# Four pieces of expert weights in a row ahead of the cluster masks, in the last pair but one

## The chip, the cores and the metric

The kernel runs on one core of a Trainium2 chip. Its engines are TensorE (PE, matrix products), VectorE (DVE), ScalarE (ACT), GpSimd (POOL) and SyncE (SP), which only issues transfers here. The metric is the device time of one execution in microseconds (us); lower is better.

## The reference

Three layers follow one another on the same 1536 tokens (2 batches of 768, width 512 = 8 heads of 64).

```
q_assign = argmax(q_n . c_n), k_assign = argmax(k_n . c_n)        # nearest of 16 centroids per head
mask     = q_assign[:, :, :, None] == k_assign[:, :, None, :]
scores   = where(mask, q k^T / sqrt(64), -1e9)
x        = softmax(scores) v                                       # clustered attention
h = relu(x @ w_in);  x2 = (s * h * h + b) @ w_out                  # dense layer, 2048 hidden
e = argmax(x2 @ w_gate);  out = gate * relu(x2 @ w1[e]) @ w2[e]    # one of 8 experts, 1024 hidden
```

## The kernel before

Products of float32 are made from a leading part (fp32r, the tensor cast) and the rest (tensor minus its cast). Weights are therefore split into two parts before use. The kernel has three blocks of code one after the other, attention, the dense layer and the experts, and all engines meet at the boundary of two blocks.

Attention works on 8 pairs of heads (NPAIR = 8, pairs 0 to 7). Pairs 0, 1, 6 and 7 are written out, pairs 2 to 5 are a loop over two pairs at a time. In each pair TensorE turns the probabilities of one head and multiplies them with v while it computes the scores of the next head: in the second half of pair p the scores of the first head of pair p + 1. Two PSUM tiles (work_ps) are used in turn. VectorE moves the scores out (L484, "clip"), ScalarE takes the exponential (L359), VectorE and ScalarE move out the turned probabilities.

The mask is made of 16 extra rows of the operands: a one-hot table of clusters (onehot_t) is copied into q2, and a scaled and shifted form of it into k2. In the first half of pair p VectorE computes the table for pair p + 1 in seven steps (L460 to L477, called clusters; its step count is oh_step). For the first head POOL then writes the two masks (first_masks, L281 and L284), counted by masked0, and the first scores of that head on TensorE wait for them. ScalarE writes those of the second head.

Beside that POOL splits weights of the experts for later use. Five pieces of 128 x 1024 per pair (EARLY = 5) are loaded by SP into w_raw, split by POOL into w_parts (split_piece: a cast at L295, then a subtraction at L298) and stored by SP in the DRAM tensor w_split. There are two buffers of each kind. SP's order is: store piece n (after split_lo counts it), then load piece n + 2 into the buffer which that split has freed. After the last pair SP loads slices 0 and 1 of the dense weights into the same two buffers, POOL splits these two as well, and SP issues slices 2 and 3 as the splits end. Then comes the boundary.

The order on each engine is that of the code. POOL's order within a pair is in pair (L308 on): first_masks stands ahead of the third piece (j = 2), behind tables, and the copies for pair p + 2 (copy_parts) stand ahead of and behind the fifth. In pairs 6 and 7 there is no pair p + 2, so tables and copy_parts fall away.

Of the kernel before, what the change touches and what calls it, by code (L numbers as in the profile page):

```python
# [19 lines left out]
NPAIR = B * H // 2  # L20
PIECE, EARLY = 1024, 5
# [16 lines left out]
def attention(nc, consts, q, k, v, centroids, w1, w2, w_split, stage, w_parts, staged, w_in_out, xT):  # L38
# [3 lines left out]
    with ctx:  # L42
# [176 lines left out]
        def _(pool):  # L219
# [17 lines left out]
            def own_instruction():  # L237

                pool.sem_inc(waits_passed, 1)

            def tables(p, i):
                pool.wait_ge(c_tables, 5)
                if later(p, 1):
                    pool.wait_ge(logits_ready, p)
                    own_instruction()
                cols = slice(0, 32) if isinstance(i, int) and i == 0 else bass.ds(32 * i, 32)
                for r, (t1, t2) in enumerate(((n_hh, n_l0), (c_hl, c_hh))):
                    out = pair_c1[:].rearrange("p r c -> p (r c)")[:, 320 * r:320 * r + 320]
                    out = out.rearrange("p (e c) -> p e c", e=2)[:, :, 0:C]
                    pool.tensor_copy(out, t1[:, cols].rearrange("p (e c) -> p e c", e=2)).then_inc(pair_c, 1)  # L250
                    out = pair_c2[:].rearrange("p r c -> p (r c)")[:, 320 * r:320 * r + 320]
                    out = out.rearrange("p (e c) -> p e c", e=2)[:, :, 0:C]
                    for e in range(2):
                        pool.tensor_copy(out[HI[e], e, :], t2[HI[e], cols].rearrange("p (e c) -> p e c", e=2)[:, e, :]) \
                            .then_inc(pair_c, 1)
                        pool.wait_ge(pair_c, 6 * p + 3 * r + 2 + e)
                        own_instruction()

            def copy_parts(p, b, x):

                for e in range(2):
                    pool.wait_ge(act_parts, 4 * p + 2 * x + e + 1)
                    own_instruction()
                    if x == 0:
                        pool.tensor_copy(q2[b][e][HI[e], :], q1[b][e][HI[e], :]).then_inc(copied, 1)
                    else:
                        pool.tensor_copy(k1[b][e][LO[e], :], k1[b][e][HI[e], :]).then_inc(copied, 1)
                    pool.wait_ge(copied, 4 * p + 2 * x + e + (-1 if later(p, 1) else 1))
                    own_instruction()

            def split(p, b, i, j):

                split_piece(EARLY * p + j, (b + j) % 2, EARLY * i + (EARLY * b + j) // 2, 1)

            def first_masks(p, b):

                pool.wait_ge(split_lo, EARLY * (p - 1) + 2)
                own_instruction()
                pool.wait_ge(oh_step, 7 * p + 7)
                own_instruction()  # L280
                pool.tensor_copy(q2[b][0][MASK[0], :], onehot_t[0:C, :]).then_inc(masked0, 1)  # L281
                pool.wait_ge(masked0, 2 * p + 1)
                own_instruction()
                pool.tensor_scalar(k2[b][0][MASK[0], :], onehot_t[64:64 + C, :], -FAR, FAR, ALU.mult, ALU.add) \  # L284
                    .then_inc(masked0, 1)
                pool.wait_ge(masked0, 2 * p + 2)
                own_instruction()
# [20 lines left out]
            def pair(p, b, i, u):  # L308
                ahead = not (isinstance(p, int) and p + 2 >= NPAIR)
                for j in range(EARLY):  # L310
                    if j == 2 and ahead:
                        tables(p + 2, i + 1)
                    if j == 2 and not (isinstance(p, int) and p + 1 >= NPAIR):
                        first_masks(p + 1, 1 - b)
                    if j == 4 and ahead:
                        pool.wait_ge(split_lo, EARLY * p + 4)
                        own_instruction()
                        copy_parts(p + 2, b, 0)
                    split(p, b, i, j)
                if ahead:  # L320
                    pool.wait_ge(split_lo, EARLY * p + EARLY)
                    own_instruction()
                    copy_parts(p + 2, b, 1)
                return u

            main_loop(pool, pair)
            for f in range(2):
                split_piece(EARLY * NPAIR + f, f, EARLY * NPAIR // 2, 2)
# [1180 lines left out]
```

## Time and profile before

| | us |
|---|---|
| median of 3 runs | 872.93 (869.79 to 872.97) |
| profiled execution | 871.1 |
| span of its trace | 869.3 |

| engine | busy us | share |
|---|---|---|
| PE | 788.7 | 91% |
| DVE | 417.6 | 48% |
| ACT | 358.2 | 41% |
| POOL | 341.7 | 39% |

The trace starts at 0 with the first instruction. Attention fills it up to about 322 us, the dense layer runs from 334 to 625, the experts from there to the end. A row of the timeline gives start, duration, engine, line and operation, the tensor written and those read, and in brackets how long the engine stood idle before it and what released it. DVE_READ_ACCUMULATOR and register steps belong to the instruction before them.

### The profile page before, as it was taken

Reading aid. Unit: us, or ns where it says so; the run is one execution under the profiler, and the core shown is the slowest. Engines: PE = TensorE matmul, PEld = TensorE weight load, DVE = VectorE, ACT = ScalarE, POOL = GpSimd, SP = SyncE. Lnnn points to the kernel's source line nnn. Section 1 sums busy time; section 2 is a strip of 40 time slices with the busy share of each in tenths; the row PEclk is TensorE's granted clock in tenths of the full one; section 3 lists DMA queues with packets and bytes.
Section 4 is the critical chain, followed back from the end, with each engine's and each line's share of the span. In section 5 each row is a group of like instructions: output and inputs, shape, how many; then the busy total and the mean of one; then the engine's idle time right before and its main releaser. Section 6 shows DMA issues by size and latency. Waiting matters only on the chain. (4 is left out here: it accounts for less than half of the span.)

```text
span 869.3 us, 13167 instructions
## 1 busy us (share of the span) xinstructions
PE 788.7 (91%) x3962; PEld 603.6 (69%) x3963; DVE 417.6 (48%) x728; ACT 358.2 (41%) x616; POOL 341.7 (39%) x369
## 2 busy tenths in 40 slices
PE   4599998999989975999999999999859979999995
PEld 3566565666656634888788878888748757787774
DVE  4667787777877645554534453433342111121120
ACT  4566767667666734443422223222103212223221
POOL 5446647575574643000166666650044000000043
PEclk9599999999999997999999999999859999999998
DMA  8319586695854783330276768878776999500992
GB/s 195 146 47 329 186 274 230 212 311 211 288 204 177 291 290 106 114 97 25 97 262 222 248 235 273 280 243 363 265 280 172 426 433 431 216 0 0 430 402 85
DMA packets 79211, 197.71 MB, mean 227 GB/s; under 512 B 31551, under 2 KB 41791, under 8 KB 72002
## 3 DMA queue, kind: packets, MB, share of 16 engines
q1 hardware_dynamic: 73986, 121.71, 41.9%
q0 software_dynamic: 5184, 75.50, 22.0%
q8 instruction: 20, 0.33, 0.2%
q14 instruction: 21, 0.17, 0.1%
HBM read 123.78 MB, written 74.45 MB: 228 GB/s over the span
## 5 line engine op out<-in xcount | busy, mean ns | idle before, releaser
L359 ACT ACTIVATE probs<-probs,low 128x768 f32<-128x768 f32 x96 | 90.0, 937 | 72.0 <-DVE probs L484 71.4
L633 PEld LDWEIGHTS probs_turned_ps<-identity,probs 128*128 128x128 f32 x576 | 66.1, 142 | 76.3 <-issue 29.3
L969 PE MATMUL h_ps<-x_hi,ring 128*128 128x512 f32 x336 | 113.1, 397 | 0.0
L633 PE MATMUL probs_turned_ps<-identity,probs 128*128 128x128 f32 x576 | 100.5, 285 | 13.1 <-DVE probs_t L491 8.6
L484 DVE TENSOR_SCALAR_CACHE_REDUCE probs<-work_ps 128x768 f32<-128x768 f32 x96 | 91.3, 951 | 43.0 <-PE work_ps L568 41.1
L887 ACT ACTIVATE act_f<-act_f,scale_bias 128x512 f32<-128x512 f32 x48 | 39.2, 817 | 171.7 <-DVE act_f L941 171.6
L568 PE MATMUL work_ps<-k,q 128*128 128x384 f32 (+1 forms) x384 | 95.3, 374 | 10.8 <-DVE q L446 6.2
L298 POOL TENSOR_TENSOR w_parts<-w_raw,w_parts 128x1024 fp32r<-128x1024 f32 x42 | 99.6, 2371 | 7.7 <-POOL w_parts L295 7.7
L1336 DVE TENSOR_TENSOR in_place<-ht_ps,h_hi 128x512 fp32r<-128x512 f32 x32 | 22.1, 692 | 152.0 <-ACT h_hi L1223 152.0
L1405 PE MATMUL h_ps<-ring,xg_hi 128*128 x256 | 85.1, 414 | 6.3 <-DMA ring<-w_split 3.7
L792 POOL CAST ring<-attn_t 128x512 fp32r<-128x512 f32 x48 | 32.8, 683 | 144.3 <-DMA attn_t<-in_moe_w_dram 144.2
L1421 PE MATMUL y_ps<-ring,h_hi 128*128 x256 | 83.2, 406 | 3.5 <-DMA ring<-w_split 3.5
L939 DVE TENSOR_SCALAR act_f<-h_ps 128x512 f32<-128x512 f32 x48 | 33.1, 690 | 109.6 <-PE h_ps L969 109.6
L568 PE MATMUL output_ps<-probs_t,v_raw 128*64 128x384 f32 x384 | 83.1, 511 | 0.0
L981 PE MATMUL x_ps<-ring 128*128 128x512 f32 x324 | 78.5, 391 | 0.0
L568 PEld LDWEIGHTS work_ps<-k,q 128*128 128x128 f32 (+1 forms) x384 | 66.3, 199 | 15.5 <-DVE q L446 8.3
L969 PEld LDWEIGHTS h_ps<-x_hi,ring 128*128 128x128 f32 x336 | 63.1, 188 | 14.7
L981 PEld LDWEIGHTS x_ps<-ring 128*128 128x128 f32 x324 | 60.8, 188 | 13.7
L334 ACT ACTIVATE probs_t<-probs_turned_ps 128x384 f32<-128x384 f32 x120 | 56.5, 478 | 27.8 <-PE probs_turned_ps L633 27.3
L1181 POOL DMA_DIRECT2D ring<-w_split x12 | 6.4, 537 | 155.4 <-PE h_ps L1405 81.7
L794 POOL TENSOR_TENSOR attn_t<-attn_t,ring 128x512 f32<-128x512 f32 x48 | 64.8, 1351 | 3.8
L969 PE MATMUL h_ps<-x_lo,ring 128*128 128x512 f32 x168 | 66.3, 395 | 0.0
(190 smaller groups left out, 1310.9 us busy)
## 6 DMA issues: line engine op xcount, KB each, us to landing
ring<-w_split POOLq DMA_DIRECT2D x16, 4096.0 KB, 18.8
w_split<-w_parts SPq DMA_DIRECT2D x40, 1024.0 KB, 5.3
w_raw<-in_moe_w_dram SPq DMA_DIRECT2D x40, 512.0 KB, 6.2
attn_t<-in_moe_w_dram SPq DMA_DIRECT2D x48, 256.0 KB, 3.1
w_split<-ring SPq DMA_DIRECT2D x48, 256.0 KB, 2.1
w_split<-attn_t SPq DMA_DIRECT2D x48, 256.0 KB, 2.5
w_raw<-in_moe_w_in_dram SPq DMA_DIRECT2D x16, 256.0 KB, 2.7
w_raw<-in_moe_w_out_dram SPq DMA_DIRECT2D x16, 256.0 KB, 3.1
```

Of the source, the lines that this page charges most:

```text
L298: pool.tensor_tensor(w_parts[x][:, 1, :], w_raw[x], w_parts[x][:, 0, :].bitcast(F32), ALU.subtract) \
L334: return act.activation(out, in_, ACT.Copy, scale=scale)
L359: act.activation(probs[e][:, t, :], probs[e][:, t, :], ACT.Exp, bias=low[e][:, t:t + 1], scale=-1.0, accum_out=sums[e][:, t:t + 1]).then_i ...
L484: dve.tensor_scalar(two(probs[e][:, t, :]), tile, -FLOOR, None, ALU.min, ALU.min, accum_out=low[e][:, t:t + 1]).then_inc(s_done, 1)
L568: return pe.matmul(out, lhsT, rhs, start=start, stop=stop)
L633: op = pe.transpose(pt[c][:, P * t:P * t + P], probs[e][:, 3 * c + t, P * block_no:P * block_no + P], identity[:])
L794: pool.tensor_tensor(w2_raw[:, m % 4, :], w2_raw[:, m % 4, :], w2_hi[:, m % 4, :].bitcast(F32), ALU.subtract).then_inc(w2_lo_done, 1)
L887: act.activation(act_f[:, f % 3, :], act_f[:, f % 3, :], ACT.Identity, bias=scale[:, 1:2], scale=scale[:, 0:1]).then_inc(act_done, 1)
L969: op = pe.matmul(h_ps[f % 2][:], weights(f, z)[:, 0, cols], x[:, a, :], start=a == 0 and (z, x) == (0, x_hi), stop=a == KD - 1 and z == 1)
L981: op = pe.matmul(x2_ps[k][:], x[f % 3][:, rows], weights(f, z)[:, 1, :], start=f == 0 and (x, z) == (act_hi, 0), stop=f == NF - 1 and x is ...
L1405: op = pe.matmul(h_ps[half][:], part[x][:, a, :], ring[:, bass.ds(base + at + w, 512)], start=a == 0 and (w, part) == (0, x_hi), stop=a == ...
L1421: op = pe.matmul(y_ps[x][:], part[f // 4][:, f % 4, :], ring[:, bass.ds(base + at + w, DM)], start=f == 0 and (w, part) == (0, h_hi), stop ...
```

## The change

In pair 6 (NPAIR - 2) first_masks moves from ahead of the third piece to ahead of the fifth, and its wait for the splits counts two more. In all other pairs its place is what it was; pair 7 makes no masks.

```diff
+            def held_back(p):
+
+                if isinstance(p, int) and p >= NPAIR - 2:
+                    return EARLY - 1 if p == NPAIR - 2 else None
+                return 2
+
-            def first_masks(p, b):
+            def first_masks(p, b, j):
 
-                pool.wait_ge(split_lo, EARLY * (p - 1) + 2)
+                pool.wait_ge(split_lo, EARLY * (p - 1) + j)
...
                 for j in range(EARLY):
                     if j == 2 and ahead:
                         tables(p + 2, i + 1)
-                    if j == 2 and not (isinstance(p, int) and p + 1 >= NPAIR):
-                        first_masks(p + 1, 1 - b)
+                    if j == held_back(p):
+                        first_masks(p + 1, 1 - b, j)
```

POOL in pair 6 before, from its second piece to its fourth; w_in and w_stored are the counts of the loads and stores of a buffer, q2_10 and k2_10 take the masks of pair 7's first head.

```order
L295 CAST w_parts1<-w_raw 128x1024 [waits w_in1,w_stored1]
L298 TENSOR_TENSOR w_parts1<-w_raw,w_parts1 128x1024 [waits split_hi]
L281 CAST q2_10<-onehot_t 16x768 [waits split_lo,oh_step]
L284 TENSOR_SCALAR k2_10<-onehot_t 16x768 [waits masked0]
L295 CAST w_parts0<-w_raw 128x1024 [waits masked0,w_in0,w_stored0]
L298 TENSOR_TENSOR w_parts0<-w_raw,w_parts0 128x1024 [waits split_hi]
L295 CAST w_parts1<-w_raw 128x1024 [waits w_in1,w_stored1]
L298 TENSOR_TENSOR w_parts1<-w_raw,w_parts1 128x1024 [waits split_hi]
```

POOL at the same place with the change, from the second piece to the masks:

```order
L301 CAST w_parts1<-w_raw 128x1024 [waits w_in1,w_stored1]
L304 TENSOR_TENSOR w_parts1<-w_raw,w_parts1 128x1024 [waits split_hi]
L301 CAST w_parts0<-w_raw 128x1024 [waits w_in0,w_stored0]
L304 TENSOR_TENSOR w_parts0<-w_raw,w_parts0 128x1024 [waits split_hi]
L301 CAST w_parts1<-w_raw 128x1024 [waits w_in1,w_stored1]
L304 TENSOR_TENSOR w_parts1<-w_raw,w_parts1 128x1024 [waits split_hi]
L287 CAST q2_10<-onehot_t 16x768 [waits split_lo,oh_step]
L290 TENSOR_SCALAR k2_10<-onehot_t 16x768 [waits masked0]
```

The two mask instructions (q2_10, k2_10) have moved behind two pairs of cast and subtraction, those of the third and fourth piece; the rest of POOL's rows are in their old order.

TensorE at the start of the second half of pair 6 before, where the masks are first needed:

```order
L568 MATMUL output_ps0<-probs_t0,v_raw0 64x384 [waits pt_odd,pt_even]
L568 MATMUL output_ps0<-probs_t1,v_raw0 64x384
L633 MATMUL probs_turned_ps0<-identity,probs1 128x128 [waits pt_even,exp_done]
L633 MATMUL probs_turned_ps0<-identity,probs1 128x128 x2
L568 MATMUL work_ps1<-k1_10,q1_10 128x384 [waits masked0,s_done]
L568 MATMUL work_ps1<-k2_10,q2_10 128x384
```

And with the change:

```order
L574 MATMUL output_ps0<-probs_t0,v_raw0 64x384 [waits pt_odd,pt_even]
L574 MATMUL output_ps0<-probs_t1,v_raw0 64x384
L639 MATMUL probs_turned_ps0<-identity,probs1 128x128 [waits pt_even,exp_done]
L639 MATMUL probs_turned_ps0<-identity,probs1 128x128 x2
L574 MATMUL work_ps1<-k1_10,q1_10 128x384 [waits masked0,s_done]
L574 MATMUL work_ps1<-k2_10,q2_10 128x384
```

Nothing has moved on TensorE (lines are 6 further down in the changed file); its first scores of pair 7 wait for masked0, which POOL now counts behind its fourth piece.

## Rows read from the trace of the kernel before

**Rows 1.** Timeline of all engines at the boundary: start, us, engine, instruction, [idle before].

```profile
320.56 1.14 DVE L511 TENSOR_TENSOR attn_t<-output_ps,recip_rows 64x384 f32<-64x384 f32 x2 [1.05 <-PE output_ps L568]
...
330.12 2.34 POOL L298 TENSOR_TENSOR w_parts<-w_raw,w_parts 128x1024 fp32r<-128x1024 f32 x1 [0.18 <-POOL w_parts L295]
...
332.90 0.51 SPq L716 DMA_DIRECT2D w_raw<-in_moe_w_out_dram  x1
...
333.96 2.19 ACT L862 ACTIVATE x_hi<-attn_t 128x512 fp32r<-128x512 f32 x4 [14.84 <-PEq L42]
...
335.37 0.79 PE L969 MATMUL h_ps<-x_hi,w_parts 128*128 128x512 f32 x1 [14.84 <-DVE x_lo L909]
```

**Rows 2.** Timeline of POOL in pairs 6 and 7.

```profile
263.60 2.39 POOL L298 TENSOR_TENSOR w_parts<-w_raw,w_parts 128x1024 fp32r<-128x1024 f32 x1 [0.18 <-POOL w_parts L295]
...
276.52 0.82 POOL L281 CAST q<-onehot_t 16x768 fp32r<-16x768 f32 x1 [10.54 <-DVE onehot_t L477]
...
277.54 0.83 POOL L284 TENSOR_SCALAR k<-onehot_t 16x768 fp32r<-16x768 f32 x1 [0.20 <-POOL q L281]
...
278.73 1.04 POOL L295 CAST w_parts<-w_raw 128x1024 fp32r<-128x1024 f32 x1 [0.36 <-POOL k L284]
...
282.26 1.04 POOL L295 CAST w_parts<-w_raw 128x1024 fp32r<-128x1024 f32 x1
...
290.04 1.04 POOL L295 CAST w_parts<-w_raw 128x1024 fp32r<-128x1024 f32 x1 [4.18 <-DMA w_raw<-in_moe_w_dram]
...
293.71 1.04 POOL L295 CAST w_parts<-w_raw 128x1024 fp32r<-128x1024 f32 x1
...
314.72 1.04 POOL L295 CAST w_parts<-w_raw 128x1024 fp32r<-128x1024 f32 x1 [1.25 <-DMA w_raw<-in_moe_w_dram]
```

**Rows 3.** Timeline of SP: issues of the loads of pieces 3, 4 and 5.

```profile
262.68 0.43 SPq L177 DMA_DIRECT2D w_raw<-in_moe_w_dram  x1
...
266.40 0.43 SPq L177 DMA_DIRECT2D w_raw<-in_moe_w_dram  x1
...
282.73 0.43 SPq L179 DMA_DIRECT2D w_raw<-in_moe_w_dram  x1
```

**Rows 4.** DMA issues at 262.68, 266.40, 282.73, 286.27, 294.05: KB, us to landing.

```profile
w_raw<-in_moe_w_dram SPq DMA_DIRECT2D x1, 512.0 KB, 6.2
...
w_raw<-in_moe_w_dram SPq DMA_DIRECT2D x1, 512.0 KB, 7.4
...
w_raw<-in_moe_w_dram SPq DMA_DIRECT2D x1, 512.0 KB, 7.1
...
w_raw<-in_moe_w_dram SPq DMA_DIRECT2D x1, 512.0 KB, 7.2
...
w_raw<-in_moe_w_dram SPq DMA_DIRECT2D x1, 512.0 KB, 5.8
```

**Rows 5.** Timelines of VectorE (cluster chain) and TensorE (pair 7's first scores) in pair 6.

```profile
270.22 0.56 DVE L466 TENSOR_TENSOR is_max<-logits,log_max 128x384 f32<-128x384 f32 x1
...
271.82 0.55 DVE L468 TENSOR_TENSOR is_max<-is_max,first 128x384 f32<-128x384 f32 x1
...
274.79 0.55 DVE L472 TENSOR_TENSOR onehot<-first,best 128x384 f32<-128x384 f32 x1
...
275.38 0.98 DVE L477 STREAM_TRANSPOSE onehot_t<-onehot 128x768 f32<-128x768 f32 x1
...
279.84 0.96 PE L568 MATMUL work_ps<-k,q 128*128 128x384 f32 x4
```

**Rows 6.** Timeline of POOL and VectorE where steps of both overlap.

```profile
20.61 0.82 POOL L265 CAST q<-q 64x768 fp32r<-64x768 f32 x1 [5.60 <-ACT q L334]
...
20.66 1.18 DVE L466 TENSOR_TENSOR is_max<-logits,log_max 128x384 f32<-128x384 f32 x1
...
264.91 1.10 DVE L497 TENSOR_SCALAR sums_eps<-sums 128x6 f32<-128x6 f32 x1
```

**Rows 7.** Stretches: length, busy us (x instructions) by engine, PEclk, DMA share, GB/s.

```profile
325.00:325.50 0.50, 0.00 (x0) 0.00 (x0) 0.00 (x0) 0.00 (x0) 0.10 (x1) 0.68 1.18 330
...
338.50:339.00 0.50, 0.50 (x3) 0.43 (x2) 0.00 (x0) 0.50 (x1) 0.00 (x0) 0.67 0.00 0
```

## The prediction

> **What bounds the kernel now.** I read the page's slices first: TensorE is busy in nearly all of them. An edit that only moves GpSimd work can pay only where TensorE stands still, so I looked for its longest gap ahead of the last stage. The timeline of all engines around it shows VectorE's last normalizing steps released by attention's last matmul at 320.56 and over at 320.56 + 1.14 = 321.70, and TensorE's next matmul at 335.37 after 14.84 us of nothing [rows 1]. In between only POOL and SP are at work: POOL splits two pieces of dense weights, the second until 330.12 + 2.34 = 332.46, SP issues the loads that wait for it until 332.90 + 0.51 = 333.41, and at 333.96, 0.55 us later, all engines go on together (the boundary of two blocks) [rows 1]. So POOL's chain of pieces sets the start of the dense stage, and attention itself would allow it at 321.70 + 0.55 = 322.25. Up to 11.7 us lie there.
>
> Why is POOL late? Its own timeline shows its longest wait at 276.52: 10.54 us, from the end of the second piece of pair 6 (263.60 + 2.39 = 265.99) until the one-hot table is made [rows 2]. The data of the third piece were in SBUF long before: its load was issued at 262.68 and landed 6.2 us later, at 268.9 [rows 3, 4]. From piece five on POOL waits for transfers (4.18 us at 290.04), since the load of piece n+2 is issued only when piece n is split and stored; two buffers go round [rows 2]. So the chain runs at the pace of its transfers, and a start that is earlier is kept to its end.
>
> **The change part by part.** No instruction is added or removed; in pair 6 alone the two mask instructions stand behind the fourth piece instead of the second. Pair 7 had none and has none; earlier pairs are as they were. Counting pair 6's pieces 1 to 5 and pair 7's 6 to 10:
>
> Piece 3 now starts when its load has landed. Piece 5 started at 290.04, 0.2 us after its load (282.73 + 7.1 = 289.83) [rows 2 to 4], so piece 3 starts at 268.9 + 0.2 = 269.1. A piece takes 3.6 us (278.73 to 282.26 is 3.53 with the next one back to back) [rows 2]: it ends at 272.7. Piece 4: load issued at 266.40, landing 7.4 us later at 273.8 [rows 3, 4], so 274.0 to 277.6.
>
> The masks: the one-hot transpose ends at 275.38 + 0.98 = 276.36 [rows 5], so they no longer wait for it but for POOL. From 276.52 to the end of the second is 277.54 + 0.83 = 278.37, 1.85 us [rows 2]; behind piece 4 with some 0.35 us for the semaphore they run from 277.95 to 279.8, 1.4 us later than now. TensorE needs them for the first scores of pair 7, at 279.84 [rows 5]: the cover is used up almost exactly. I cost this at 0 to 0.5 us of TensorE, and the last matmul moves from about 320.5 to at most 321, which is still not what the stage waits for.
>
> Piece 5: SP issues its load 0.4 us after piece 3, at 273.1, and now sooner than before. With the 7.1 us that this load took it lands at 280.2; POOL is free at 279.8 + 0.36 = 280.2; start 280.4 in place of 290.04, 9.6 us earlier. Piece 6: load at 278.0, landing after 5.8 to 7.2 us (7.2 is the load that started piece 6 before, 5.8 the next one behind it) [rows 4]: 283.8 to 285.2, POOL free at 284.0. It starts between 284.0 and 285.4 in place of 293.71: 8.3 to 9.7 us earlier. Behind it the same transfers follow at the same distances (10 us for two pieces: 293.71 to 314.72 for pieces 6 to 10 is four pieces in 21.0 us) [rows 2]. I take 9.3 us for the whole chain, nearer to piece 5's figure since even the later bound assumes the slower landing. SP's queue has nothing else that moves: its stores and loads keep their order, and the v load for pair 7, issued right behind piece 4's load, is ahead of all that is now issued earlier. The boundary then falls at 333.96 - 9.3 = 324.7, still 2.4 us behind what attention allows (322.25), so the chain stays the bound and the 11.7 us are not all had.
>
> **VectorE and POOL side by side** is the price I am least sure of. At 20.66 VectorE's comparison of two SBUF tensors took 1.18 us, where the same step at 270.22 takes 0.56; POOL's cast had begun at 20.61 and ended at 21.43, about when the last 0.56 us of it began [rows 5, 6]. A tiny step of 6 columns took 1.10 us at 264.91 and ended with POOL's subtraction (265.99) [rows 2, 6]. So such steps stand still until POOL's instruction is over. The moved pieces now lie over this chain: piece 3's subtraction would start at 270.3 and piece 4's at 275.2, and the steps come at 270.22 and 274.79, with one more between them [rows 5]. If VectorE is first by a hair, POOL waits 0.5 us; if POOL is first, VectorE waits up to 2.4 us (the subtraction, 2.39) [rows 2], and with it the scores' eviction behind it and the one-hot table. One such loss moves the masks from 279.8 to about 281.0 and TensorE by 1 to 2.5 us; attention ends by 324.2, and the boundary can still be at 324.7 to 324.8. So the first loss is nearly free, a second is not. The sum keeps 0 for it, the range takes 3 us.
>
> The Trainium skill (SBUF — State Buffer, Who interferes with whom) says the pair of ports that the two engines share is an exclusive lock that whoever issues first keeps for its whole instruction, and that a VectorE instruction with two SBUF inputs contends with a GpSimd one that reads SBUF. By that rule, the row at 20.66 agrees, each of the three steps could wait; the third rival below prices the same from rows.
>
> **The clock.** The granted clock was full until within 325.00 to 325.50 (mean 0.68), while TensorE's last matmul had ended at about 320.5, and rose within 338.50 to 339.00 (0.67), with matmuls from 335.37 on [rows 1, 7]. So the first 3.5 us of the dense stage ran at 1.2 GHz, which costs half of it, 1.7 us, against 2.4 GHz. With the gap shortened from 14.8 to about 5 us this is either paid as now or, partly or wholly, not: 0 to 1.7 us of further gain. I keep 0 in the sum, since a gap of 5 us is still longer than the 4.7 us after which it fell here.
>
> **The sum.** Everything behind the boundary is released by TensorE or counts from the boundary, so I carry the shift to the end: the profiled execution took 871.1 us, 1.8 of it outside its span of 869.3. 871.1 - 9.3 = 861.8. The median of the runs is 872.93, which would give 863.6. I state 862.2, between the two and nearer the profiled one.
>
> **The rivals.** (1) As above, 8.3 to 10.3 us gained: 860.8 to 864.6 by either base. Chance 0.52. (2) The clock stays up, or the chain gains all of 9.7 and more: 9.3 + 1.7 = 11.0, or 860.1 from 871.1, at best 11.7 + 1.7 = 13.4, 857.7. For it: the gap shrinks to a third. Against it: 5 us is not short. Chance 0.25. (3) VectorE loses the race more than once in pair 6, and again at its tiny step of the next head, where piece 5 now runs: TensorE loses 3 to 6 us, attention ends at 324.7 to 327.7, and the boundary is 0.55 behind: 325.3 to 328.3, a gain of 5.7 to 8.7. 862.4 to 865.4 from the profiled run, to 867.2 from the median. Against it: outside the three steps VectorE's work in that stretch reads PSUM, and the order of who is first is a matter of 0.1 us each time. Chance 0.14. (4) The start is won but a later stage takes it back, because a weight ring or a transfer there has a time of its own: within 0.5%, 870. Nothing in the order speaks for it. Chance 0.06. (5) Slower: the masks hang on piece 4's load now, and every microsecond by which that landing is late stops TensorE. It decides once attention's end is later than the present boundary allows, that is by 333.96 - 322.25 = 11.7 us, and is measurable 4.4 us beyond, which needs this load to take 16 us longer than its 7.4. At 17 us the time is 871.1 + 5.3 = 876.4. No load here came near it. Chance 0.03.
>
> **How the numbers follow.** 0.5% of 872.93 is 4.4 us, about what a measurement of this kernel can tell from no change. Cases 1 to 3 are all faster by more than this: 0.91. Case 4 is the same: 0.06. Case 5 is slower: 0.03. The range of 858.5 to 866.0 holds case 1 and most of 2 and 3, some 0.85 together; its low end is the clock kept with most of the cap, its high end two lost races on the higher base.
>
> **What would show it.** POOL's wait before the mask cast falls from 10.54 to under 1 us; piece 3's cast is near 269.1, piece 5's near 280.4, piece 6's near 284.5. The boundary is near 324.7, with POOL and SP last before it. TensorE's scores wait less than 1 us for the masks. VectorE's steps at 270 and 275 keep 0.56 us or show the stretching. The dense stage from its first matmul to the end keeps its length, but for the clock at its start. It would be wrong if TensorE's end of attention moved past 324, or if the pieces behind piece 6 came at other distances than 10 us for two.

## The result

| | before | after |
|---|---|---|
| median of 5 runs each, same chip | 872.93 (869.79 to 873.42) | 863.37 (861.67 to 865.16) |
| profiled execution | 871.1 | 861.67 |
| span of its trace | 869.3 | 859.9 |

The ratio is 0.990, with a 95% interval of 0.9883 to 0.9916: the change makes the kernel 9.6 us faster. 862.2 was forecast, with a range of 858.5 to 866.0.

To compare traces I count from one step just ahead of the change, VectorE's transpose of pair 6's logits: 267.61 in the trace of before, 268.02 in that of after. I call this the mark.

```profile
267.61 0.98 DVE L460 STREAM_TRANSPOSE logits<-work_ps 128x768 f32<-128x768 f32 x1 [0.19 <-PE work_ps L568]
```

```profile
268.02 0.98 DVE L466 STREAM_TRANSPOSE logits<-work_ps 128x768 f32<-128x768 f32 x1 [0.20 <-PE work_ps L574]
```

| us | before | after | difference |
|---|---|---|---|
| start to the mark | 267.61 | 268.02 | +0.41 |
| mark to attention's last matmul | 52.92 | 53.91 | +0.99 |
| mark to the boundary (ScalarE's x_hi) | 66.35 | 56.96 | -9.39 |
| boundary to first dense matmul | 1.41 | 1.41 | 0 |
| first dense matmul to VectorE's l_max (end of the dense layer) | 290.16 | 289.50 | -0.66 |
| routing: l_max to the experts' first matmul | 20.40 | 20.40 | 0 |
| experts, to the end | 223.37 | 223.61 | +0.24 |

All lines but the second add up to the span: 0.41 - 9.39 - 0.66 + 0.24 = -9.40. The second is not in that sum, since the boundary didn't wait for it.

POOL's timeline of after answers to [rows 2] (start, duration, line, operation, in brackets the idle time and its releaser):

```profile
269.76 1.04 POOL L301 CAST w_parts<-w_raw 128x1024 fp32r<-128x1024 f32 x1 [3.36 <-DMA w_raw<-in_moe_w_dram]
270.98 2.46 POOL L304 TENSOR_TENSOR w_parts<-w_raw,w_parts 128x1024 fp32r<-128x1024 f32 x1 [0.18 <-POOL w_parts L301]
274.68 1.04 POOL L301 CAST w_parts<-w_raw 128x1024 fp32r<-128x1024 f32 x1 [1.24 <-DMA w_raw<-in_moe_w_dram]
275.90 2.47 POOL L304 TENSOR_TENSOR w_parts<-w_raw,w_parts 128x1024 fp32r<-128x1024 f32 x1 [0.18 <-POOL w_parts L301]
278.64 0.82 POOL L287 CAST q<-onehot_t 16x768 fp32r<-16x768 f32 x1 [0.26 <-POOL w_parts L304]
279.65 0.82 POOL L290 TENSOR_SCALAR k<-onehot_t 16x768 fp32r<-16x768 f32 x1 [0.20 <-POOL q L287]
280.83 1.04 POOL L301 CAST w_parts<-w_raw 128x1024 fp32r<-128x1024 f32 x1 [0.36 <-POOL k L290]
...
284.82 1.04 POOL L301 CAST w_parts<-w_raw 128x1024 fp32r<-128x1024 f32 x1 [0.39 <-DMA w_raw<-in_moe_w_dram]
...
305.70 1.04 POOL L301 CAST w_parts<-w_raw 128x1024 fp32r<-128x1024 f32 x1 [1.47 <-DMA w_raw<-in_moe_w_dram]
...
316.39 1.04 POOL L301 CAST w_parts<-w_raw 128x1024 fp32r<-128x1024 f32 x1 [7.08 <-DMA w_raw<-in_moe_w_out_dram]
...
321.13 2.35 POOL L304 TENSOR_TENSOR w_parts<-w_raw,w_parts 128x1024 fp32r<-128x1024 f32 x1 [0.18 <-POOL w_parts L301]
```

The wait of 10.54 us ahead of the mask cast is 0.26 us now, and it ends with POOL's own subtraction. Less 0.41, piece 3 starts at 269.35 (forecast 269.1), piece 4 at 274.27 (274.0), the masks are done at 280.06 (279.8), piece 5 starts at 280.42 (280.4) and piece 6 at 284.41 (284.0 to 285.4). From there to piece 10 at 305.70 it is 20.88 us for four pieces, 21.0 before.

The boundary, as in [rows 1], from the timelines of VectorE, SP's queue (SPq), ScalarE and TensorE in turn:

```profile
321.97 1.15 DVE L517 TENSOR_TENSOR attn_t<-output_ps,recip_rows 64x384 f32<-64x384 f32 x2 [1.05 <-PE output_ps L574]
```

```profile
323.93 0.51 SPq L722 DMA_DIRECT2D w_raw<-in_moe_w_out_dram  x1
```

```profile
324.98 1.15 ACT L868 ACTIVATE x_hi<-attn_t 128x512 fp32r<-128x512 f32 x2 [4.46 <-PEq L42]
```

```profile
320.25 1.68 PE L574 MATMUL output_ps<-probs_t,v_raw 128*64 128x384 f32 x8
326.39 0.80 PE L975 MATMUL h_ps<-x_hi,w_parts 128*128 128x512 f32 x1 [4.46 <-DVE x_lo L915]
```

VectorE is through at 323.12, SP's queue at 324.44; 0.54 us later all go on. The chain of pieces is still last, 1.3 us behind attention. TensorE's gap of 14.84 us is 4.46 us.

VectorE's steps of the one-hot table, as in [rows 5, 6], and last the tiny step of 6 columns behind them:

```profile
270.63 0.57 DVE L472 TENSOR_TENSOR is_max<-logits,log_max 128x384 f32<-128x384 f32 x1
...
272.23 1.62 DVE L474 TENSOR_TENSOR is_max<-is_max,first 128x384 f32<-128x384 f32 x1
...
275.23 0.90 DVE L478 TENSOR_TENSOR onehot<-first,best 128x384 f32<-128x384 f32 x1
...
282.95 1.52 DVE L503 TENSOR_SCALAR sums_eps<-sums 128x6 f32<-128x6 f32 x1
```

Three of them are stretched: 0.55 to 1.62, 0.55 to 0.90, and the tiny one at L503, 0.16 before at this place, to 1.52. The first began at 272.23 while POOL's subtraction ran until 270.98 + 2.46 = 273.44, and ended 0.41 us behind it. The second began beside POOL's cast (until 275.72) and also ended 0.41 us behind it; the tiny one ended with the subtraction of piece 5, at 284.47 and 284.44. The scores of pair 7 then start at 280.62 (280.21 on the time scale of before, where it was 279.84), so 0.37 us late, and behind the tiny step TensorE waits once more, for ScalarE:

```profile
280.62 0.94 PE L574 MATMUL work_ps<-k,q 128*128 128x384 f32 x4
...
287.93 0.55 PE L639 MATMUL probs_turned_ps<-identity,probs 128*128 128x128 f32 x3 [0.48 <-ACT probs_t L340]
```

The clock, as in [rows 7] (behind the stretch its length, then the busy times of PE, its weight loads, DVE, ACT and POOL, TensorE's granted clock, the share of the DMA engines and GB/s):

```profile
326.00:326.50 0.50, 0.11 (x1) 0.11 (x1) 0.50 (x2) 0.50 (x2) 0.50 (x2) 0.50 0.55 201
326.50:329.00 2.50, 2.50 (x6) 2.02 (x7) 2.50 (x4) 1.62 (x3) 0.69 (x1) 0.50 0.16 7
329.00:329.50 0.50, 0.50 (x3) 0.36 (x3) 0.46 (x1) 0.03 (x1) 0.00 (x0) 0.59 0.07 4
```

It fell all the same, at 326.0, and rose within the last of these stretches: the mean of 0.59 puts it at 329.4. So the dense stage ran at 1.2 GHz from its first matmul at 326.39 for some 3.0 us (3.5 before).

### The profile page after: what moved, and what is told of

It is laid out like the page before. It is cut to its first block and busy times, and to the rows that moved or that the text cites. A ratio compares the mean times of both kernels' runs of the same rounds, so it can differ in the third digit from the quotient of the medians.

```text
span 859.9 us, 13167 instructions
## 1 busy us (share of the span) xinstructions
PE 789.1 (92%) x3962; PEld 603.9 (70%) x3963; DVE 423.0 (49%) x728; ACT 358.1 (42%) x616; POOL 340.8 (40%) x369
```

## The experiments

Diffs are against the changed kernel, unless it is said otherwise. Lines of a kernel with added code are a few further down. "Boundary" is counted from the mark.

### The masks one piece later, not two

```diff
-                    return EARLY - 1 if p == NPAIR - 2 else None
+                    return 3 if p == NPAIR - 2 else None
```

> The change done halfway: in pair 6 the masks stand ahead of the fourth piece, so only the third piece is moved ahead of them. Theory A (the gain is the start of the chain of transfers, each piece's load being released by the split two pieces before it): piece 3 starts near 269.5, piece 4 behind the masks near 278.7 to 279 in place of 282.3, piece 5 near 282.4 (its load was issued early, POOL is what it waits for), piece 6 by its own load near 289, 4.6 us earlier than in the kernel before, and since the last piece (the tenth) is of piece 6's parity, the boundary comes 4.5 to 5 us earlier than before: span 864.5, time 866 to 868. Theory B (each piece that is moved into the waiting time is worth its own 3.6 us, whatever the transfers do): 3.6 us, 869.3. Theory C (the masks' place is all that counts): no gain, 873.

868.02 us (867.34 to 869.86, 10 runs), before 873.16 in 13 runs: ratio 0.9947 (0.9931 to 0.9963), about half of the gain. Boundary 61.04, 5.31 earlier than before. POOL's timeline:

```profile
267.65 1.04 POOL L301 CAST w_parts<-w_raw 128x1024 fp32r<-128x1024 f32 x1 [3.40 <-DMA w_raw<-in_moe_w_dram]
...
274.85 0.82 POOL L287 CAST q<-onehot_t 16x768 fp32r<-16x768 f32 x1 [3.53 <-DVE onehot_t L483]
...
277.06 1.04 POOL L301 CAST w_parts<-w_raw 128x1024 fp32r<-128x1024 f32 x1 [0.36 <-POOL k L290]
...
280.60 1.04 POOL L301 CAST w_parts<-w_raw 128x1024 fp32r<-128x1024 f32 x1
...
288.05 1.04 POOL L301 CAST w_parts<-w_raw 128x1024 fp32r<-128x1024 f32 x1 [3.85 <-DMA w_raw<-in_moe_w_dram]
```

POOL waits 3.53 us for the one-hot table again. From the mark (265.89 here) pieces 4, 5, 6 start at 11.17, 14.71 and 22.16; before, pieces 3, 4, 5 started at 11.12, 14.65 and 22.43. So the chain is the old one, one piece ahead, and one piece is worth about 5 us. The gain is the place of the masks in the chain.

### The masks still later, behind piece 5

```diff
-                    return EARLY - 1 if p == NPAIR - 2 else None
+                    return None
...
+                if isinstance(p, int) and p == NPAIR - 2:
+                    first_masks(p + 1, 1 - b, EARLY)
```

> One piece further than the change: in pair 6 the masks stand behind the fifth piece. Theory A: the chain gains at most 0.6 us more (piece 5 no longer waits for the masks), but the masks are done only near 286, so TensorE stands still some 5.5 us before pair 7's first scores, attention ends near 328.5, and the boundary, held by attention, comes near 329: span 864, a gain of only 5 us over the kernel before. Rival (TensorE's wait is absorbed, as POOL's chain is the bound): the span is 859 to 860 as with the change.

867.56 us in one run, before 873.16 in 13 runs. Boundary 63.16, attention's last matmul 61.67 from the mark (266.81 here), 8.75 later than before. TensorE's timeline and the clock:

```profile
278.73 0.55 PE L641 MATMUL probs_turned_ps<-identity,probs 128*128 128x128 f32 x3
284.49 1.62 PE L576 MATMUL work_ps<-k,q 128*128 128x384 f32 x4 [5.21 <-POOL k L290]
...
288.71 1.63 PE L576 MATMUL work_ps<-k,q 128*128 128x384 f32 x4
```

```profile
282.00:283.00 1.00, 0.00 (x0) 0.00 (x0) 0.00 (x0) 0.00 (x0) 0.74 (x2) 1.00 0.65 262
283.00:284.00 1.00, 0.00 (x0) 0.00 (x0) 0.00 (x0) 0.00 (x0) 0.80 (x2) 0.76 0.96 393
...
290.00:291.00 1.00, 1.00 (x7) 0.59 (x7) 0.62 (x1) 0.00 (x0) 1.00 (x1) 0.83 1.12 385
```

TensorE waits 5.21 us for the masks. In this wait its clock falls to 1.2 GHz, between 283 and 284, and the groups of four matmuls take 1.62 us in place of 0.96 until about 290. The stretch of slow clock is some 5.8 us, half of it lost, which with the wait makes 8.1 of the 8.75 us. The rest comes late in pair 7, where the tiny step is stretched once more (1.99 us at 318.15) and TensorE waits 0.47 us behind it. The boundary is now VectorE's, 0.31 us behind its last step (329.66, 329.97). So of the places tried, ahead of piece 5 is the last good one, and here the wait cost more than its own length.

### Pieces 3 to 5 of pair 6 without reads of SBUF

```diff
+                blind = isinstance(n, int) and n in range(EARLY * (NPAIR - 2) + 2, EARLY * (NPAIR - 1))
...
+                if blind:
+                    pool.memset(w_parts[x][:, 0, :].bitcast(F32), 0.0).then_inc(split_hi, 1)
...
+                    pool.memset(w_parts[x][:].rearrange("p z c -> p (z c)").bitcast(F32), 0.0).then_inc(split_lo, 1)
+                    return
```

> Pieces 3, 4 and 5 of pair 6 are not split: POOL fills both parts with zeros by memset (which reads nothing) in place of cast and subtraction, so these three pieces' weights are left out; loads and stores are as in the changed kernel. Theory A with the shared port: VectorE's second and third chain steps, 1.62 and 0.90 us in the changed kernel, are back at 0.55, its small step of six columns at 282.95, 1.52 us there, is at 0.16, and TensorE's attention ends 0.7 to 1.0 us earlier; the boundary stays with POOL's chain, so it moves by less than 0.7 us and the span stays within 859 to 861. Rival (the us that TensorE loses in pair 6 stand in the result one for one): the span falls by the full 1.0 us beyond what the chain itself moves. Rival (the steps were not stretched by POOL): 1.62 and 0.90 remain.

VectorE's steps that answer to those at 272.23, 275.23 and 282.95 of after:

```profile
272.28 0.56 DVE L481 TENSOR_TENSOR is_max<-is_max,first 128x384 f32<-128x384 f32 x1
...
275.25 0.55 DVE L485 TENSOR_TENSOR onehot<-first,best 128x384 f32<-128x384 f32 x1
...
282.65 0.48 DVE L510 TENSOR_SCALAR sums_eps<-sums 128x6 f32<-128x6 f32 x1
```

The stretching of the first two is gone and most of the third's; attention's last matmul is 52.91 from the mark, as before. So TensorE's lost 1.0 us comes from POOL's splits in pair 6. The memsets are also shorter, and the masks done 0.7 us earlier, so this run alone does not say what part the late masks have and what part the stretched steps. The timeline of the changed kernel does: its scores of pair 7 are 0.37 us late behind the masks, and the lag grows to 1.00 us at the wait of 0.48 us behind the tiny step. The run with the load put forward in the kernel before, below, has that step stretched alone. The boundary is at 56.02 and the time 861.8 us (one run): the memsets are shorter than the splits, so the chain itself is some 0.9 us earlier, and none of this comes from TensorE.

### The first dense load ahead of the last store

```diff
+                    if isinstance(p, int) and p == NPAIR - 1 and j == EARLY - 1:
+                        sp.wait_ge(split_lo, EARLY * NPAIR - 1)
+                        load_dense(sp, w_in_out, stage, 0, w_in)
...
-            for f in range(4):
+            for f in range(1, 4):
```

The new lines stand in SP's loop of stores, ahead of the last store. The load of slice 0 was issued behind that store, so behind the end of piece 10's split, though its buffer was free one piece earlier. POOL's wait of 7.08 us at 316.39 stands behind it.

> The changed kernel with one more edit: SP issues the load of dense slice 0 as soon as pair 7's fourth piece is split, ahead of its wait for the fifth, in place of behind the fifth's store. Theory A: slice 0 is split from about 311 in place of 316.4, slice 1 from about 315.9, SP is through at 320.5, and now attention's own end (VectorE at 323.1) holds the boundary at 323.1 + 0.55 = 323.7: 1.3 us earlier than in the changed kernel, though POOL's chain is 3.5 us earlier. With TensorE's gap then 3.2 us in place of 4.5 the clock may stay at its full level at the start of the dense layer, 1.4 us more at best. So 860.6 to 862 beside 863.4. Rival (POOL's chain is still all): 3.5 us, 859.9 even at the low clock, with the boundary at 321.5.

862.83 us (861.86 to 863.37, 4 runs) with a ratio of 0.9881 (0.985 to 0.9912), not told apart from the change. The dense pieces start at 311.00 and 315.91, which from the mark is 5.1 and 3.7 us earlier, but the boundary only 1.43 earlier (55.53):

```profile
321.77 1.14 DVE L520 TENSOR_TENSOR attn_t<-output_ps,recip_rows 64x384 f32<-64x384 f32 x2 [1.05 <-PE output_ps L577]
```

```profile
323.22 1.15 ACT L871 ACTIVATE x_hi<-attn_t 128x512 fp32r<-128x512 f32 x2 [2.90 <-PEq L42]
```

It stands 0.31 us behind VectorE: that is attention's floor, the earliest boundary that attention's own end allows. The clock fell nevertheless, though TensorE's gap was only 2.90 us: at 325.55, when the dense matmuls had been running since 324.63, and for 3.4 us. It also fell early at the dense layer's end (windows there; l_max is at 617.37):

```profile
608.00:609.00 1.00, 0.80 (x8) 0.83 (x8) 0.19 (x2) 0.09 (x1) 0.00 (x0) 0.93 0.47 197
609.00:610.00 1.00, 1.00 (x6) 1.00 (x7) 0.56 (x1) 0.00 (x0) 0.00 (x0) 0.50 1.08 459
...
611.00:617.00 6.00, 5.81 (x29) 5.71 (x28) 1.53 (x3) 0.00 (x0) 0.00 (x0) 0.50 0.76 259
```

From the last product of the dense layer to l_max it is 11.4 us here, against 9.3 in after; the 2.1 us are more than the boundary gave.

### The same edit in the kernel before

```diff
+                    if isinstance(p, int) and p == NPAIR - 1 and j == EARLY - 1:
+                        sp.wait_ge(split_lo, EARLY * NPAIR - 1)
+                        load_dense(sp, w_in_out, stage, 0, w_in)
```

(against the kernel before, with the loop from 1 as above)

> The kernel before with SP's load of dense slice 0 issued as soon as pair 7's fourth piece is split, and nothing else changed. Theory A: slice 0 is split from about 320.2 in place of 325.4, slice 1 by its own load from about 325.3 in place of 328.9, so the boundary comes 3.5 us earlier, at 330.5, and the whole amount is had since attention's floor (322.3) is far: 869.4 beside 872.9. Together with the change the two edits would give 9.4 + 3.5 = 12.9 if nothing stood in the way; by the floor they give 10.7 to 12.1.

868.35 us (866.96 to 870.62, 6 runs), before 871.73 in 9 runs: ratio 0.9958 (0.9935 to 0.998). Boundary 62.16, 4.19 earlier than before. The same edit is worth 4.2 us at the boundary where the chain is far behind attention, and 1.4 where it is 1.3 behind.

This trace also shows the tiny step stretched by itself. From the mark to this step TensorE starts each group of scores where it did before, within 0.01 us. Then come, on VectorE, POOL and TensorE:

```profile
310.70 1.99 DVE L500 TENSOR_SCALAR sums_eps<-sums 128x6 f32<-128x6 f32 x1
```

```profile
310.31 2.35 POOL L301 TENSOR_TENSOR w_parts<-w_raw,w_parts 128x1024 fp32r<-128x1024 f32 x1 [0.18 <-POOL w_parts L298]
```

```profile
313.42 0.55 PE L636 MATMUL probs_turned_ps<-identity,probs 128*128 128x128 f32 x3 [0.47 <-DVE probs_t L494]
```

The step ends 0.03 us behind POOL's subtraction, and attention ends at 53.60 from the mark, 0.68 later than before. With the masks ahead of piece 4 the same step took 2.18 us, and attention ended 0.87 late. There the stretched comparison of the one-hot table (1.64 us) had cost TensorE nothing.

### The dense slices without their low parts

```diff
+                if isinstance(n, int) and n >= EARLY * NPAIR:
+                    pool.memset(w_parts[x][:, 1, 0:32].bitcast(F32), 0.0).then_inc(split_lo, 1)
+                    return
```

> The changed kernel without the subtraction of dense slices 0 and 1 on POOL (a memset of 32 columns counts in its place, so the low parts of these two slices are left out). POOL's chain ends 3.5 to 4.5 us earlier. Theory A (attention's own end is a floor at 323.7 on the changed kernel's time): the boundary moves by 1.3 us only, to about 323.7, span 858.6 at the low clock and down to 857.2 with the clock kept. Rival (no floor, the chain is all): 3.5 us or more, boundary at 321, span 856.4 or less.

862.86 us in one run. Two subtractions of 2.36 us go, the boundary moves by 1.54 (55.42), and again stands 0.32 us behind VectorE's last step (323.35, 323.67). Another way of shortening the chain ends at the same floor.

### The masks on ScalarE

```diff
-                    return EARLY - 1 if p == NPAIR - 2 else None
+                    return None
...
+                        if isinstance(p, int) and p == NPAIR - 2 and e == 0 and step in (7, 8):
+                            masks(p + 1, nb, 0, step - 7)
```

> In pair 6 ScalarE writes the two masks of pair 7's first head (in its free stretches behind the fourth and fifth exponential of that half), and POOL splits all five pieces in a row. Theory A: masks are done near 279.5, so TensorE does not wait for them, but the steps of VectorE that POOL stretches remain; POOL's piece 5 starts when its load has landed, near 279.9 in place of 280.8, so the boundary is 0.3 to 0.9 us earlier than in the changed kernel: 862.5 to 863.4. Rival (the masks on ScalarE push out its other work): TensorE waits for ScalarE at the turned probabilities, attention ends later than 323.7, 864 or more.

862.94 us (861.81 to 864.74, 4 runs), ratio 0.9896 (0.9865 to 0.9927), boundary 57.20, attention's end 54.01: the same as the change. Piece 5 starts 0.9 us earlier (11.90 from the mark against 12.81), but piece 10 does not (37.91 against 37.68). So the 2 us that POOL spends on the masks fall into time in which it would otherwise wait for transfers, and the place in the queue was all that cost.

That attention ends at the same time is chance. The tiny step is not stretched behind piece 5 here (0.16 us), but ScalarE, with the first mask ahead of its copy, keeps TensorE waiting, as the rival had it:

```profile
277.82 0.55 PE L641 MATMUL probs_turned_ps<-identity,probs 128*128 128x128 f32 x3 [0.69 <-ACT probs_t L340]
```

### The changed kernel again

No edit.

> The changed kernel, unaltered, once more, on the same chip as the next three. In the profiles so far the stretch from the dense layer's last product to the routing takes between 8.8 us (clock falls late) and 11.4 us (clock falls early), and the first matmuls of the dense layer run slow for 2.8 to 4.9 us, without any edit to either. Theory A (what differs from run to run in these places is when the clock falls, not the kernel): this profile has the same boundary, 56.9 us behind VectorE's logits transpose of pair 6 (within 0.7), and the same sum of dense layer and tail within 289 to 293, wherever the clock falls; the times spread by 2 to 4 us again: median 862 to 865. Rival (the change itself set the shorter tail of 9.3 us that its first profile shows): tail within 0.3 us of 9.3 again.

864.78 us (863.92 to 865.56, 4 runs), before 872.9 in 7 runs: ratio 0.9905 (0.9873 to 0.9936). The boundary is at 57.16 and attention's end at 54.01, within 0.2 us of the first trace. (The run with TensorE kept at work, below, has the same code up to attention's end, and its boundary is at 57.75, so the spread of the chain is nearer 0.8 us.) The clock's term repeats less well:

```profile
326.00:327.00 1.00, 0.00 (x0) 0.00 (x0) 0.72 (x2) 1.00 (x3) 1.00 (x6) 0.71 1.05 347
327.00:332.00 5.00, 4.97 (x12) 3.91 (x13) 3.10 (x4) 2.81 (x4) 0.82 (x2) 0.50 0.24 48
332.00:333.00 1.00, 1.00 (x4) 0.81 (x3) 0.45 (x1) 0.00 (x0) 0.00 (x0) 0.50 0.87 310
333.00:334.00 1.00, 1.00 (x5) 0.77 (x5) 0.97 (x3) 0.00 (x0) 0.00 (x0) 0.87 0.08 16
```

From the first dense matmul at 327.03 the clock is low for some 6.2 us, where the first trace had 3.0, and the time to the last dense product is 281.60 us, not 280.22. The end of the layer takes 10.3 us, not 9.3. Together with 0.65 us in the experts this makes 3.1 of the 3.7 us by which this span is longer.

### TensorE kept at work through the gap

```diff
+            pe.wait_ge(recip_copied, 2 * NPAIR)
+            for t in range(20):
+                pe.transpose(w[0][:, 0, 0:P], identity[:], identity[:])
```

A turning is a transpose of the identity matrix into a PSUM tile that nobody reads.

> The changed kernel with 20 turnings of the identity matrix on TensorE behind attention's last product, into a free PSUM tile that nobody reads: 2.7 us of work in the gap of 4.5 us. Theory A: the boundary stays near 325.0, the granted clock stays at 2.4 GHz through the gap, the first matmuls of the dense layer run at 0.22 us each at once instead of 0.42 for 2.8 us, so 1.4 us less: span 858.5, time 862.0 beside 863.4. Rival (the matmuls of the gap don't keep the clock up): no difference. Rival (the dense layer's start is held by something else, as the casts and loads of its first weights): the clock stays up but the span falls by less than 0.7 us.

860.91 us (859.53 to 861.83, 4 runs), ratio 0.9863 (0.9832 to 0.9894), whose interval overlaps with that of the change. The boundary is at 57.75, 0.8 later than in after: piece 10 starts 0.45 us later, and SP's last issue took 0.85 us in place of 0.51. The clock stays up over the boundary:

```profile
325.00:327.00 2.00, 1.45 (x6) 1.04 (x7) 2.00 (x4) 2.00 (x4) 1.34 (x3) 1.00 0.39 110
```

From the first dense matmul to the last dense product it is 278.85 us, in after 280.22: 1.4 us, about half of the slow 3.0. But the clock fell earlier at the layer's end, and that took 11.4 us in place of 9.3.

### Load first and TensorE kept at work

```diff
+                    if isinstance(p, int) and p == NPAIR - 1 and j == EARLY - 1:
+                        sp.wait_ge(split_lo, EARLY * NPAIR - 1)
+                        load_dense(sp, w_in_out, stage, 0, w_in)
...
-            for f in range(4):
+            for f in range(1, 4):
...
+            pe.wait_ge(recip_copied, 2 * NPAIR)
+            for t in range(8):
+                pe.transpose(w[0][:, 0, 0:P], identity[:], identity[:])
```

> Both edits at the boundary: SP's load of dense slice 0 ahead of the fifth store, and 8 turnings of the identity matrix (1.1 us) behind attention's last product. Theory A: boundary at attention's own end, 1.3 to 1.4 us ahead of the changed kernel's; clock kept, first dense matmuls at 0.22 us each, dense layer to its last product in 278.9 us in place of 280.2; so 2.7 us less than the changed kernel on the same chip, less or more 2 us by when the clock falls in the tail. Rival (gap now too short for the clock to fall anyway, the turnings add nothing): same as the load edit alone, 861 to 863.

860.12 us (858.1 to 861.36, 4 runs), ratio 0.9858 (0.9826 to 0.989); the changed kernel had 864.78 on this chip beside it. Span 856.3; the boundary is at 56.20, again 0.32 us behind VectorE. That is 0.7 later than with the load alone, since the tiny step is stretched twice (1.50 and 1.46 us) and attention ends at 54.71. The dense part up to its last product takes 278.83 us at full clock, its end 8.8. It is the fastest version by its median, and beats both kernels; the interval of the run with twenty turnings overlaps with its own.

### TensorE kept at work in the routing too, and everything together

```diff
+            def keep(n):
+                for t in range(n):
+                    pe.transpose(ht_ps[0][:, 0, :], identity[:], identity[:])
+
+            keep(12)
...
+            keep(26)
```

(20 turnings at the boundary, 19 at the end of the dense layer, 62 in the routing)

> The changed kernel with 20 turnings of the identity matrix in the gap at the boundary, 19 between the turnings and logits behind the dense layer, and 62 in TensorE's waits of the routing, all into PSUM that nobody reads. Theory A: the clock stays at 2.4 GHz from attention to the experts: dense 278.9, tail 9.0 or a little less, routing's three groups of products half as long (2.5, 2.7 and 2.8 us to 1.3 to 1.5 each), first expert product 4.2 in place of 6.0 us: 1.4 + 0.3 to 2.4 + 3.5 + 1.8 = 7 to 9 us less than the changed kernel: 855 to 857. Rival (a turning that is still running when the data come delays them, at 0.14 us each): less than 4 us gained.

861.75 us (860.16 to 862.76, 4 runs), ratio 0.9876 (0.9844 to 0.9908). The routing took 18.12 us in place of 20.40, the experts 225.03 in place of 223.61. That takes back more than half. TensorE's waits there for transfers into the ring of expert weights are 8.5 us, in after 7.0. But in the traces with the routing as it was these waits run from 4.9 to 8.2 us, and the experts took 223.1 to 224.2, so the waits as the cause are likely and not shown. The 20 turnings didn't hold the clock this time; it fell at 327.55, 1.5 us after the first dense matmul, for 3.4 us.

The last kernel has this, the load first, the masks on ScalarE and 8 turnings at the boundary.

> Everything together: the changed kernel with the masks of pair 7's first head on ScalarE, the load of dense slice 0 first, 8 turnings at the boundary, and the turnings in tail and routing. Theory A: the warm routing's time less 1.3 us by attention's floor, and up to 0.5 us by TensorE's wait for the masks that falls away: 853 to 856. Rival (once the boundary is held by attention, ScalarE's extra masks cost TensorE): no better than the warm routing alone.

862.47 us, in four executions from 856.32 to 867.05, ratio 0.9857 (0.9796 to 0.9918): no conclusion about the sum of the edits. What its trace (one of the two long executions, 867.05) does show is a lost race. VectorE's steps, and POOL's subtractions beside them:

```profile
270.36 2.74 DVE L477 TENSOR_TENSOR is_max<-logits,log_max 128x384 f32<-128x384 f32 x1
...
275.94 2.39 DVE L483 TENSOR_TENSOR onehot<-first,best 128x384 f32<-128x384 f32 x1
```

```profile
270.33 2.37 POOL L307 TENSOR_TENSOR w_parts<-w_raw,w_parts 128x1024 fp32r<-128x1024 f32 x1 [0.18 <-POOL w_parts L304]
...
275.53 2.38 POOL L307 TENSOR_TENSOR w_parts<-w_raw,w_parts 128x1024 fp32r<-128x1024 f32 x1 [0.18 <-POOL w_parts L304]
```

POOL begins 0.03 us ahead, VectorE's 0.56 us become 2.74; 0.41 us ahead, and they become 2.39. The one-hot table is 2.5 us later than in after, ScalarE waits for it with the first mask (1.96 us), TensorE for the copy that ScalarE makes behind that mask (2.23 us), its clock falls at 281.0, and attention's end is at 58.08 from the mark, 4.2 us behind that of after. The boundary then is attention's (59.58). The trace of the kernel with the warmed routing has the same two losses (2.64 and 2.40), with its masks on POOL; attention's end is at 55.11 there and the boundary at 58.23. Up to attention's end that is the code of the change itself.

## Why the prediction came out

**What was right.** The bound: POOL's chain of pieces, held up 10.5 us by an instruction for which TensorE had no hurry. It was forecast 9.3 us earlier and came 9.39; the single pieces were met within 0.3 us, and the end, 871.1 - 9.3 = 861.8, was 861.67. That the end is met so closely is luck: the other stages moved by +0.41, -0.66 and +0.24 us and cancel here, while the second trace of the same kernel is 3.7 us longer. That it is this chain is shown by moving its length in four ways: one piece less of lead takes away 4.1 us (61.04 against 56.96), a load put forward in the kernel before gives 4.2, and with two other cuts the boundary stops at attention's end plus 0.3. That the transfers pace the chain behind piece 5 is shown by pieces 6 to 10 at their old distances, and by the masks on ScalarE, which save POOL 2 us and the kernel nothing. The masks' cover was seen as used up almost exactly; the run with the masks behind piece 5 shows the edge.

**Attention's floor** was given with 0.55 us behind VectorE's last step. It is 0.31 when VectorE is last; 0.55 holds when SP's queue is. A quarter of a microsecond, of no weight here.

**TensorE's loss** was put at "0 to 0.5 us of TensorE, and the last matmul moves from about 320.5 to at most 321". For the masks that was right: the first scores came 0.37 us late. But attention ended 0.99 us later, at 321.5 on the time scale of before. The rest comes with the wait of 0.48 us at 287.93, behind the stretched step of L503. In the kernel before with the load put forward, where this step alone was stretched, TensorE waits 0.47 us behind it and ends 0.68 us late, and the run with memsets brings back the whole. The prediction had seen the step (1.10 us at 264.91), but let it cost something only together with lost races; it also says that outside the three steps VectorE's work in that stretch reads PSUM, and this one reads SBUF. The sum kept 0 for the race, and 0 was right for the end, for another reason than that nothing was lost: attention had 2.4 us to spare and used 1.0 of them.

**The race.** VectorE was first at L472 by 0.35 us (270.63 against 270.98), and the next step lost the rest of POOL's subtraction. The Trainium skill (SBUF — State Buffer, Who interferes with whom) has it that only a GpSimd instruction that reads SBUF holds up a VectorE one with two SBUF inputs, and that the one issued first keeps the ports to its end; the traces agree: 1.62 us beside a subtraction, 0.56 beside a memset, 2.74 where POOL came first by 0.03. The tiny step of L503 has one input, and there a memset still leaves 0.48 of the 1.52. Rival 3's lost races are therefore real, in traces of two kernels whose code ahead of them is nearly the same. One of them is the changed kernel's own code up to attention's end, one of the seven traces that have this code in pair 6. The two losses were not independent: the first moved the later step from 7.2 us behind the mark to 8.1, and so behind the start of POOL's next subtraction at 7.7. The rival had TensorE lose 3 to 6 us, which put the boundary 0.6 to 3.6 us behind the forecast, by attention's end. With the masks on POOL and two steps lost TensorE lost 2.2 us (55.11 against 52.92), and the boundary came 1.3 us later than in after (58.23 against 56.96), but by the other way: POOL waited 1.60 us for the one-hot table, and its chain moved by 1.04 at piece 5 (13.85 from the mark against 12.81) and stayed last.

**The clock.** 0 of 0 to 1.7 us was kept, and rival 2 got a quarter of the chances. The clock fell in both traces of the changed kernel. Rival 2 did not come about, but "kept" understates it: the slow stretch was 3.0 us in one trace and 6.2 in the other, and the dense stage up to its last product 280.22 and 281.60 where it had been 280.78. So the term is -0.6 to +0.8 us and changes from run to run. Where the clock stayed up it was worth 1.4 us against after, about half of the slow 3.0. The reason given for 0 was that a gap of 5 us is "still longer than the 4.7 us after which it fell here". The gap came out at 4.46 us, shorter than that, and the clock fell 4.1 us into it; it also fell where the gap was 2.9 us, in the run with the load put first. So 0 was met, but not by its reason, and that is luck.

**The other rivals.** Nothing was taken back later (routing the same, experts +0.24), and no landing was late: 7.6 us for piece 4's load. Lateness was priced too low, though. Rival 5 took each microsecond of it as one; the run with the masks behind piece 5 has 5.2 us of wait and 8.75 of loss, 2.9 of it at the low clock.

## What to carry to other kernels

Where a long gap stands ahead of a stage, find what was last at the boundary, follow it back to the one place where it stood still with its data at hand, and see for whom it waited: here an urgent chain of transfers stood in order behind an instruction that was not yet needed. Before counting the gain find the floor, the end of the next-latest branch; each further edit on the same chain is cut off there (4.2 us became 1.4). And put a needed instruction no later than its user: here TensorE lost 5.2 us by its wait and then 2.9 us more by the clock that fell in it.

## What the runs showed of the hardware

- TensorE's clock after a wait. It fell within the 5.21 us wait for the masks, at 4.1 us into the gap of 4.46, with a gap of 2.90 us 0.9 us after the work had begun again, and with one of 2.23 us (in the last kernel) 0.3 us after. The work behind ran slow for 3.0 to 6.2 us. Eight turnings in the gap (1.09 us of work, 1.88 us idle after it) or twenty kept it up in two traces and didn't in two others. So filling a gap is no sure cure here.
- At the end of the dense layer, where TensorE has small products with pauses, the clock falls at a time that differs between runs of code that is the same there: the stretch took 8.8 to 11.4 us. Together with the slow start it makes 2.4 of the 3.7 us between the two traces of the changed kernel, as much as most of the further edits could bring. The later the clock fell, the shorter the stretch: 2.9 us behind the last product with 11.4 in all, 6.1 with 9.3, 7.6 with 8.8. What sets that time stays open.
- VectorE's comparison of two SBUF tensors, 0.56 us alone, took up to 2.74 us beside POOL's 2.37 us subtraction. It started some 2.6 us behind the mark. Where the subtraction had started by then, at 2.47 and 2.58, it took 2.64 and 2.74 us, and where that started later, from 2.75 on, at most 0.79. So a few tenths of a microsecond decide, and kernels with the same code up to that place came out either way.
- VectorE's step on 128 x 6 elements, with one input in SBUF, took 0.16 us alone and 1.5 to 2.2 us beside POOL's subtraction, with whose end it ended; beside a memset it took 0.48. Stretched that far it cost TensorE a wait of 0.5 to 0.7 us, in the changed kernel and in the two runs where it alone stood in the way.
- The boundary of two blocks came 0.31 to 0.32 us behind VectorE's last step, and 0.55 us behind SP's queue.
